# Softmax reciprocals by way of DRAM, and two PSUM banks for the main values, in an attention and MLP kernel

### Which function is being tuned?

```python
scores = scores - np.max(scores, axis=-1, keepdims=True)
attn = np.exp(scores)
attn = attn / (np.sum(attn, axis=-1, keepdims=True) + 1e-09)
return np.matmul(attn, v)
```

```python
a = x @ w1
b = x @ w2
x = (a * b @ w3) @ w_out     # first MLP
h = x @ w_in                 # second MLP
e = np.exp(h - np.max(h, axis=-1, keepdims=True))
solu = h * (e / (np.sum(e, axis=-1, keepdims=True) + 1e-09))
# layer norm of solu with gain g_ln, then @ w_out
```

### What does the change do?

The reciprocals of a pair are transposed as one 128 by 128 block (nine columns used, the others zero) into a free part of the tail's bank. VectorE copies the eight rows to rT, ScalarE's DMA queue stores them in DRAM, and two DMAs of SyncE's queue load them back as rmain, each row broadcast to 64 partitions. The division of the main values now takes place one pair later, and the main values alternate between banks 6 and 7.

```diff
+            def load_r(p):
+
+                e.wait_ge(r_stored, 16 * (p + 1))
+                since(e, xmain_ready, p)
+                for c in range(2):
+                    wide = rmain[64 * c:64 * c + 64, :].rearrange("p (t n) -> p t n", n=P)
+                    e.dma_start(wide, r_dram[p % 2][:, c, :].partition_broadcast(64)).then_inc(rmain_loaded, 16)
+
             def load_pair(p, par, more=True):
 
                 load_kb(p, par)
+                if p >= 3:
+                    load_r(p - 3)
                 e.wait_ge(prep_step, PREP * (p + 1))
                 load_q(p + 1)
...
             load_pair(PAIRS - 2, 0, False)
             load_kb(PAIRS - 1, 1)
+            load_r(PAIRS - 4)
             e.wait_ge(pv_all, PAIRS - 2)
             load_v(PAIRS - 1, 1)
+            for p in range(PAIRS - 3, PAIRS):
+                load_r(p)
             for n in range(NWA, NWA + NWO):
                 load_raw(n)
...
                 e.transpose(ps[:, TB + NU % 2, 0:P], prob[:, x:x + P], ident[:, :])
 
-                e.transpose(ps[:, TB + NU % 2, P:2 * P], rinv[:, NSTAT - 1, :].broadcast_to([P, P]), ident[:, :])\
+                e.transpose(ps[:, TB + NU % 2, RC:RC + P], rinv[:, :], ident[:, :])
+                e.transpose(ps[:, TB + NU % 2, P:2 * P], rinv[:, NSTAT - 1:NSTAT].broadcast_to([P, P]), ident[:, :])\
                     .then_inc(trans_done[NU], 1)
...
                 if units[0] == 0:
-                    since(e, xmain_ready, p)
+                    since(e, xmain_ready, p - 1)
...
-                        mm = e.matmul(ps[64 * c:64 * c + 64, OB, P * t:P * t + P], v[:, c, j, :],
+                        mm = e.matmul(ps[64 * c:64 * c + 64, OB + par, P * t:P * t + P], v[:, c, j, :],
                                       pT[:, block:block + P], start=(j == 0), stop=(j == t))
...
                 e.wait_ge(pT_ready[NU], p + 1)
+                e.wait_ge(rT_ready, p + 1)
...
-            def spread_rinv(p):
-
-                e.wait_ge(rwide_ready, p + 1)
-                for t in range(QT):
-                    mm = e.transpose(ps[:, RB, P * t:P * t + P],
-                                     rwide[:, 2 * t:2 * t + 2, :].rearrange("p c d -> p (c d)"), ident[:, :])
-                mm.then_inc(rinv_spread, 1)
...
-            def widen_rinv(p):
-                e.wait_ge(rinv_ready, p + 1)
-                since(e, rinv_spread, p)
-                e.activation(rwide[:, :, :], rinv[:, 0:2 * QT, :].broadcast_to([P, 2 * QT, D]), ACT.Copy)\
-                    .then_inc(rwide_ready, 1)
-
-            def copy_rinv(p):
-                e.wait_ge(rinv_spread, p + 1)
-                since(e, xmain_ready, p)
-                e.activation(rmain[:, :], ps[:, RB, :], ACT.Copy).then_inc(rmain_ready, 1)
+            def store_r(p, par):
+
+                e.wait_ge(rT_ready, p + 1)
+                e.dma_start(r_dram[par].rearrange("t c n -> (t c) n"), rT[:, :]).then_inc(r_stored, 16)
...
             def pair(p, i, par, before, more):
+                if before:
+                    store_r(p - 1, 1 - par)
                 for u in range(NU):
-                    if u == 5:
-                        widen_rinv(p)
...
             pair(PAIRS - 1, PAIRS // 2 - 1, 1, True, False)
+            store_r(PAIRS - 1, 1)
             mlp1_hidden(0, 4)
...
                     e.tensor_copy(pT[:, PTOFF[NU]:PTW], ps[:, TB + NU % 2, 0:2 * P]).then_inc(pT_ready[u], 1)
+                    since(e, r_stored, 16 * p)
+                    e.tensor_copy(rT[:, :], ps[0:2 * QT, TB + NU % 2, RC:RC + P]).then_inc(rT_ready, 1)
                     return
...
-            def divide_main(p):
-
-                e.wait_ge(rmain_ready, p + 1)
+            def divide_main(p, par):
+
+                e.wait_ge(rmain_loaded, 32 * (p + 1))
                 e.wait_ge(pv_main, p + 1)
-                e.tensor_tensor(xT[:, bass.ds(p * S, QT * P)], ps[:, OB, :], rmain[:, :], ALU.mult)\
+                e.tensor_tensor(xT[:, bass.ds(p * S, QT * P)], ps[:, OB + par, :], rmain[:, :], ALU.mult)\
                     .then_inc(xmain_ready, 1)
...
-                    if u == 1 and before:
-                        divide_main(p - 1)
+                    if u == 1 and p >= 2:
+                        divide_main(p - 2, par)
+                    if u == NU - 2 and not more:
+                        divide_main(p - 1, 1 - par)
```

More of the change, by code:

```diff
@@ L72, with attention_mlp @@
 OB = 6
-RB = 7
-def attention_mlp(nc, qT, kT, v_main, v_tail, s_in, w3T, w_out1, w12, w_in, w_out2, g, w3o_dram, rel_dram, out):
+RC = 3 * P
+def attention_mlp(nc, qT, kT, v_main, v_tail, s_in, w3T, w_out1, w12, w_in, w_out2, g, w3o_dram, rel_dram, r_dram, out):
     f32, f32r, bf16 = mybir.dt.float32, mybir.dt.float32r, mybir.dt.bfloat16
@@ L141, in attention_mlp @@
             rsume = sb(ph, "rsume", [P, NSTAT])
-            rinv = sb(ph, "rinv", [P, NSTAT, 1])
-            rwide = sb(ph, "rwide", [P, 2 * QT, D])
+            rinv = sb(ph, "rinv", [P, P])
+            rT = sb(ph, "rT", [2 * QT, P])
             rmain = sb(ph, "rmain", [P, QT * P])
@@ L196, in attention_mlp @@
         pT_ready = sems("pT_ready", NU + 1)
-        klo_ready, rwide_ready, rinv_spread = sem("klo_ready"), sem("rwide_ready"), sem("rinv_spread")
-        rmain_ready = sem("rmain_ready")
+        klo_ready, rT_ready = sem("klo_ready"), sem("rT_ready")
+        r_stored, rmain_loaded = sem("r_stored"), sem("rmain_loaded")
         pv_main, pv_all, xmain_ready, x_ready = sem("pv_main"), sem("pv_all"), sem("xmain_ready"), sem("x_ready")
@@ L380, in _ @@
             step(e.memset(one[:, :, :], 1.0))
+            step(e.memset(rinv[:, NSTAT:], 0.0))
             step(e.memset(prob[:, POFF[-1] + S:], 0.0))
@@ L700, in pair @@
                             transpose_last(p)
-                            spread_rinv(p)
                         next_scores(u)
@@ L893, in pair @@
                         copy_pT(p, NU - 1)
-                    if u == NU - 1 and not more:
-                        copy_rinv(p)
                     if u < 3:
@@ L903, in pair @@
                         mlp1_hidden(0, u - 3)
-                    if u == NU - 1 and more:
-                        copy_rinv(p)
                     if u == 0 and not more:
@@ L1113, in pair @@
                         e.wait_ge(rsume_ready, p + 1)
-                        e.reciprocal(rinv[:, :, 0], rsume[:, :]).then_inc(rinv_ready, 1)
+                        e.reciprocal(rinv[:, 0:NSTAT], rsume[:, :]).then_inc(rinv_ready, 1)
                     if u not in ACT_COPIES and u < NU - 1:
@@ L1139, in _ @@
             pair(PAIRS - 1, PAIRS // 2 - 1, 1, True, False)
-            divide_main(PAIRS - 1)
+            divide_main(PAIRS - 1, 1)
             divide_tail(PAIRS - 1)
@@ L1255 @@
     args.append(nc.dram_tensor("rel_dram", (PAIRS, NB, 2, 2, S), f32).ap())
+    args.append(nc.dram_tensor("r_dram", (2, QT, 2, P), f32).ap())
     args.append(nc.dram_tensor("out", (TOK, DM), f32, kind="ExternalOutput").ap())
```

### What does the profiler show before the change?

The page is one execution under the profiler, slowest core; times in us unless marked ns, Lnnn a source line. Parts: engine busy times, 40 slices in busy tenths (PEclk is TensorE's granted clock), DMA queues, the critical chain, the costliest instruction groups (busy, mean ns, idle before and its releaser), DMA issues.

```text
span 753.4 us, 12731 instructions
## 1 busy us (share of the span) xinstructions
PE 735.9 (98%) x4790; PEld 670.9 (89%) x4790; DVE 364.0 (48%) x782; ACT 289.7 (38%) x639; POOL 221.9 (29%) x192
## 2 busy tenths in 40 slices
PE   8998999999998999999999999999899999999998
PEld 7777888988888999999999999999788888888886
DVE  4765567667763331212212122026876565665653
ACT  3537777787773222312212222124132233222331
POOL 4746999999930530000000000005610000000000
PEclk9999899999999999999999999999999999999999
DMA  7687888778630240000000000000000000000001
GB/s 228 194 223 240 195 217 197 191 190 208 149 88 1 72 153 1 1 1 0 0 0 0 0 0 0 0 1 29 28 12 16 28 14 28 26 15 28 14 28 43
DMA packets 26059, 53.82 MB, mean 71 GB/s; under 512 B 5168, under 2 KB 13360, under 8 KB 26032
## 3 DMA queue, kind: packets, MB, share of 16 engines
q1 hardware_dynamic: 26032, 53.47, 25.9%
HBM read 41.19 MB, written 7.55 MB: 65 GB/s over the span
## 4 chain that ended last, share of the span: by engine, by line
PE 87%; DVE 5%; DMA 3%; ACT 2%; POOL 2%; issue 1%; SPq 0%; DVEq 0%; POOLq 0%; ACTq 0%
PE ps L675 27%; PE ps L792 13%; PE ps L767 13%; PE ps L738 12%; PE ps L600 6%; PE ps L632 5%; PE ps L574 3%; DMA w_raw<-w_out 2%; PE ps L575 2%; PE ps L776 2%; DVE w_lo L1042 1%; DVE wb_lo L1147 1%; PE ps L645 1%; DMA raw<-w 1%; PE ps L653 1%; PE ps L582 1%
## 5 line engine op out<-in xcount | busy, mean ns | idle before, releaser
L675 PE MATMUL ps<-x_hi,wa_hi 128*128 128x384 f32 x384 | 128.7, 335 | 0.8 <-issue 0.8
L675 PE MATMUL ps<-x_hi,wa_lo 128*128 128x384 f32 x384 | 128.3, 334 | 0.0
L675 PE MATMUL ps<-x_lo,wa_hi 128*128 128x384 f32 x384 | 128.3, 334 | 0.0
L1104 DVE TENSOR_TENSOR ab<-a_sb,ps 128x384 f32<-128x384 f32 x48 | 26.6, 554 | 190.1 <-ACT a_sb L882 190.1
L849 ACT ACTIVATE prob<-prob,nmax 128x128 f32<-128x128 f32 (+2 forms) x144 | 82.8, 576 | 35.8 <-DVE nmax L1069 35.6
L457 POOL TENSOR_SCALAR wb_hi<-raw 128x1024 fp32r<-128x1024 f32 x4 | 5.4, 1343 | 243.4 <-PE ps L675 243.2
L675 PEld LDWEIGHTS ps<-x_hi,wa_hi 128*128 128x128 f32 x384 | 72.1, 188 | 1.1 <-issue 1.0
L675 PEld LDWEIGHTS ps<-x_lo,wa_hi 128*128 128x128 f32 x384 | 72.1, 188 | 0.0
L675 PEld LDWEIGHTS ps<-x_hi,wa_lo 128*128 128x128 f32 x384 | 72.1, 188 | 0.0
L882 ACT ACTIVATE a_sb<-ps 128x384 f32<-128x384 f32 x48 | 23.6, 492 | 125.5 <-PE ps L675 125.5
L497 POOL TENSOR_TENSOR st<-st,mhalf 128x1 f32<-128x1 f32 x18 | 9.9, 549 | 187.9 <-DVE st L1182 187.9
(11 more groups left out here) (130 smaller groups left out, 1527.0 us busy)
## 6 DMA issues: line engine op xcount, KB each, us to landing
qraw<-qT SPq DMA_DIRECT2D x32, 288.0 KB, 4.4
kraw<-kT SPq DMA_DIRECT2D x32, 288.0 KB, 4.5
kb<-kst SPq DMA_DIRECT2D x16, 288.0 KB
out<-osb SPq DMA_DIRECT2D x18, 256.0 KB, 2.0
vv<-v_main SPq DMA_DIRECT2D x16, 256.0 KB, 4.5
raw<-w SPq DMA_DIRECT2D x8, 512.0 KB, 6.4
w_raw<-w3T SPq DMA_DIRECT2D x7, 512.0 KB, 4.6
w_raw<-w_out SPq DMA_DIRECT2D x8, 256.0 KB, 4.4
```

What stands on the lines that cost most here:

```text
L675: mm = e.matmul(o, x[:, f, ws], y[:, k, :], start=(k == 0 and t == 0), stop=(k == KT - 1 and t == 2))
L1104: e.tensor_tensor(ab[:, f % 2, :], a_sb[:, f % 2, :], ps[:, 2 * (f % 2) + 1, 0:NT], ALU.mult)\
```

### What were the times without the change?

| what | us |
|---|---|
| median of three runs (753.35 to 755.02) | 754.99 |
| profiled execution, its own time | 755.1 |
| its span | 753.4 |
| TensorE busy in the span | 735.9 (98%) |
| TensorE busy in 140 to 180 (attention) | 39.86 of 40 |
| VectorE busy in 140 to 180 | 27.17 |
| ScalarE busy in 140 to 180 | 32.84 |
| GpSimd busy in 140 to 180 | 36.52 |
| mean busy share of the DMA engines in 140 to 180 | 0.79 |
| granted TensorE clock in 140 to 180, of full | 1.00 |

### Faster or slower?

The edit cost 0.54% of the run time.

The changed kernel took 760.3 us (median of five runs, 757.56 to 760.96) against 755.02 us of the kernel before (five runs, 753.35 to 756.67). The ratio is 1.0054, with a 95% interval of 1.0034 to 1.0073: slower by about 4 us, clear of noise, and still inside the 2% that count as the same. The ratio compares all executions and is not the quotient of the two medians, which lie 5.3 us apart. The forecast was 755.6 us with a range up to 758.5 us. Measured again beside three of the experiments, the same kernel had the ratio 1.0035 (1.0013 to 1.0057); the two intervals overlap, so the cost is known only as 0.35 to 0.54%, 2.6 to 4.1 us.

What follows compares the result with a forecast made beforehand. The prediction took TensorE to bound the attention stage, about 10.7 us per pair of heads. Its sum was 755.0 - 1.4 (fewer transposes) + 2.0 (last pair's wait) = 755.6 us, range 752.5 to 758.5.

Steps and rivals of the forecast that it cites:

- 1.4 us for fewer transposes: End of each pair in attention: TensorE saves some 0.07 us, about 1 us over 15 pairs, plus 0.33 us in the last.
- 2.0 us for the last pair: End of attention: store and broadcast load run one after the other, about 4.8 us; TensorE waits about 2 us for x_ready.
- The weight splits ... cost nothing: After the last pair: splits waiting for x_ready start later, but TensorE wants the first some 15 us later; cost nothing.
- the strongest way to slower: Attention stage: 512 more packets per pair make inputs late, 0.3 us TensorE wait in 15 pairs, 760 us; slower overall 0.26.

### Why was the prediction wrong?

The main cause of the slowdown is the width of the broadcast loads, 256 KB a pair of heads written to SBUF to carry 4 KB of reciprocals. With the change left as it is but the loads cut to 4 of 64 partitions (the other rows divided by old values), the kernel took 755.68 us, 0.9998 of the kernel before (0.9986 to 1.0011), against 1.0054 and 1.0035 in two measurements of the full change. Beside it on the same chip, the same 256 KB in longer rows took 1.0040 (1.0021 to 1.0059).

The prediction's sum was the old time less 1.4 us for fewer transposes plus 2.0 us for the last pair. What failed is what the sum put at nothing: the traffic of the loads in the attention stage, which the prediction named but left out of the sum and of its range, and the weight splits that start later. The two traces of the full change show the second as a wait of 1.04 and 0.70 us. The first is what those traces leave of the 2.6 to 4.1 us, some 1.5 to 2.5 us; it vanished with the bytes. The two terms that it did have came out near their size, one of them partly by luck.

- **Where the saving goes: right.** Three fewer transposes a pair look like 0.33 us. The prediction said that ScalarE's copy of the last transposed unit, which holds the PSUM bank that the next transposes write, leaves only 0.07 us of it. The pair period fell from 10.68 to 10.62 us, and a wait of 0.24 us for that copy appeared. Over 15 pairs this is 1 us, as forecast. That a faster copy would free the rest is not shown: with the late values multiplied ahead of these transposes the wait was gone, and the period was 10.69 us.
- **The last pair waits for its reciprocals: right in kind, right in size partly by luck.** The prediction gave store and load at least 2.0 us each, 4.8 us together, and TensorE a wait of about 2 us for x_ready, the signal that all of attention's output is there. Measured were 5.2 us from the store's issue to the division, and a wait of 1.83 us (1.71 us in a second trace). But the small store was in DRAM after 1.2 us, and the broadcast load took 4.0 us until the division ran; the two errors cancel. With the last store issued one hidden block earlier the wait was 0.48 us.
- **"The weight splits ... cost nothing": wrong.** The prediction looked only at when TensorE wants the split weights, and there it had time. It did not ask what a later split runs beside. The weights' loads were queued behind the last broadcast load, and the first split began 9.0 us after TensorE's late values of the last pair instead of 3.4; GpSimd's last subtraction then fell onto VectorE's ab_lo (the low part of the product that the next matmuls read) of the eighth hidden block (before, onto that of the seventh, and nobody waited). The eighth took 2.60 us instead of 0.56, and TensorE waited 1.04 us (0.70 in the second trace). With two weight loads issued ahead of the last broadcast the ab_lo took 1.54 us and the wait was gone. Where the two instructions meet is a matter of tenths of a microsecond: with the loads cut to 4 partitions the ab_lo began 0.19 us ahead of the subtraction and took 0.56 us. The Trainium skill, page "SBUF — State Buffer", section "Who interferes with whom", says that a VectorE instruction with two SBUF inputs contends with a GpSimd instruction that reads SBUF; ab_lo has two SBUF inputs, and the traces agree.
- **The DMA engines: named as the strongest way to slower, left out of the sum.** The prediction priced late inputs at 0.3 us a pair, 760 us in all, and put that outside its range. The measured median was 760.3 us. The share of busy DMA engines rose from 0.80 to 0.96, and in one execution of 760.53 us (the change with the last store earlier) VectorE stopped for the broadcast reciprocals three times, in alternate pairs, for 1.9 to 2.5 us, and GpSimd for the queries three times, for 2.3 to 2.9 us; the twelve periods lost 5.7 us, part of it at a granted clock of 0.50 behind the third stop. So the mechanism is the one named, but it comes in lumps where a 512 KB weight load is queued ahead, not as 0.3 us everywhere. That 760 us is near the measured median is therefore no proof of the price. In the stage the loads took 4.2 us (median) to land, up to 6.2 in the first trace and up to 8.0 in that of 760.53 us.

The closing stretch (last pair's late values to the first copy of the first MLP's output) sums it up: 22.72 us before, 25.50 and 25.06 after, 24.35 with the last store earlier, 24.36 with two weight loads ahead of the last broadcast, 26.56 with the late values multiplied ahead of the transposes (the one trace whose end ran partly at half clock), 25.41 with the same bytes in a quarter of the packets, 22.72 with the loads cut to 4 partitions. That accounts for 2.3 to 2.8 us of cost, and the pairs and the last pair's fewer transposes give 1.2 us back. The two traces of the full change, whose divisions waited at most 0.5 us in the stage, thus account for 1.1 to 1.6 us, while the two measurements say 2.6 to 4.1 us. The rest fits late landings in a part of the executions, which disappear with the bytes, but only one trace shows them at full size (another shows one of 1.0 us). The times point the same way: 21 of the 44 executions with full loads took more than 758 us, and none of the 78 of the kernel before and with the loads cut to 4 partitions. (Five of the 21 are all the executions with the late values ahead of the transposes, which has a longer period of its own.) That late landings lengthened the others is argued, not shown. The rest of the spread between executions is not the broadcast's: with the loads cut it was 6.2 us.

### What carries over to other kernels?

Before moving a small vector through DRAM to have it broadcast, price the bytes that arrive, not those that matter: 4 KB became 256 KB a pair, on DMA engines that were already 0.80 busy. A wait for such a load belongs late on an engine that takes its instructions in order, and the last turn of a pipeline, where nothing is left to cover the round trip, needs its store as early as its data allows. When a change delays work on an engine with slack, look at what that work will now run beside, as well as at who is waiting for it.

### What was not expected of the hardware?

- The same 256 KB a pair in 512 packets of 512 B or in 128 packets of 2 KB kept the DMA engines equally busy (0.96 and 0.95 in 88 to 196 us), and the time did not tell them apart (ratios 1.0035 to 1.0054 and 1.0040). The bytes are read as often as they are written: HBM read rose from 41.19 to 45.38 MB, 16 times 256 KB.
- The broadcast of 4 KB to 2 x 64 partitions on otherwise idle engines took from the store's issue to the division 5.2 us, that to 2 x 4 partitions 3.1 us: the width alone costs 2.1 us of latency.
- VectorE's ab_lo and GpSimd's subtraction of the weight split do not share time, they take turns. In the seven traces that have such a case, an ab_lo that began during a subtraction of 2.40 us ended 0.40 to 0.45 us after that subtraction, whether it then took 0.56 or 2.80 us. Where the ab_lo began first, the subtraction took 2.55 to 2.79 us instead: a lead of 0.03 us decided who waited.
- A wait of TensorE's can be followed by a stretch at half clock: the granted clock was 0.50 behind waits of 1.75 us (in the stage) and 2.31 us (at the end), but stayed at 1.00 behind others of 1.82 and 1.83 us.
- The third reciprocal began at 86.1 to 89.9 us in nine traces, ahead of most of what the change does, and the first, ahead of all of it, at 59.5 to 62.2; a difference of 3.8 us in two spans can come from the first stage alone.
